# Raw-weight loads, preparing passes and first-pair score banks placed anew in a fused attention and two-layer kernel

## The diff under test

Several things are moved, with the same arithmetic. The first pair's scores of units 3 to 5 go to banks that are idle then and no longer wait for the maxima, and the memory part of pairs 0 to 3 goes to `m_bk`, so two of the transposes of probabilities (`turn_p` 0 and 1) come ahead of it; their copies move with them. The low parts of the first layer's output weights (`split_w2`) are spread over steps 5 and 6, and its products wait for them block by block. For the last six tiles, the passes that prepare the second layer (`add_x`, `split_xc`, `low_xc`, `add_w`, `split_wc`, `low_wc`, `split_w3`, `low_w3`) stand between a tile's own passes rather than behind them, and earlier. On the DMA queue, raw weights for columns 4 and 5 come ahead of blocks 2 to 11 of `w_out2`, and those for column 6 after four of them.

```diff
--- before.py
+++ after.py
@@ -193,11 +193,15 @@
-        def s_tile(tile):
+        def s_tile(g, tile):
             if tile == TAIL_TILE:
-                return s_bk[:, 0:2, 0:HALF]
+                return (s_bk if g else m_bk)[:, 0:2, 0:HALF]
             u = [tile in unit for unit in UNITS].index(True)
             at = 0 if tile == UNITS[u][0] else keys(UNITS[u][0])
+            if g == 0 and u > 2:
+                return (t_bk[0], t_bk[1], o_bk)[u - 3][:, at:at + keys(tile)]
             return s_bk[:, BANK[u], at:at + keys(tile)]
@@ -206,9 +210,15 @@
-        def memory_part(n):
+        def memory_part(g, n):
             tiles = (MAIN, ST - MAIN)[n]
-            return t_bk[n][:, 0:tiles * 2 * VC].rearrange("p (i h c) -> p i h c", i=tiles, h=2)
+            if g < M0 - 1:
+                o = (m_bk[:, 1, :], m_bk[:, 0, P:512])[n]
+            else:
+                o = t_bk[n]
+            return o[:, 0:tiles * 2 * VC].rearrange("p (i h c) -> p i h c", i=tiles, h=2)
@@ -375,7 +385,7 @@
         W2_HI_MID, W2_HI_END = {4: (0, 1)}, {4: (2, 3, 4), 5: (5, 6, 7)}
-        W2_LO_MEM, W2_LO_PHI = {5: (2, 3, 4)}, {4: (0, 1), 5: (5, 6, 7)}
+        W2_LO_PHI, W2_LO_TILE = {4: (0, 1)}, {5: (2, 3, 4), 6: (5, 6, 7)}
@@ -470,12 +480,15 @@
             sp.wait_ge(h_ready, TILES)
-            for n in range(1, NR + 1):
+            for n in range(1, NR + 3):
                 load_wc(n)
             sp.wait_ge(yt_ready, TILES)
-            for f in range(2, FB2):
+            for f in range(2, 6):
                 load_w3(f)
-            for n in range(NR + 1, STEPS):
+            load_wc(NR + 3)
+            for f in range(6, FB2):
+                load_w3(f)
+            for n in range(NR + 4, STEPS):
                 load_wc(n)
@@ -708,6 +721,8 @@
                     keep_both(g - 2)
+                if g:
+                    keep_pt(g - 1, 0)
                 for n in range(2, 6):
@@ -715,7 +730,6 @@
                 if g:
-                    keep_pt(g - 1, 0)
                     keep_pt(g - 1, 2)
@@ -779,38 +793,40 @@
             moe_square(t + 1, True)
-            moe_y(t, True)
+            split_xc(0, B11)
             moe_x(t + 3, x_done(t + 3))
             moe_exp(t + 2)
+            split_xc(0, B21)
+            moe_y(t, True)
             moe_square(t + 2)
-            act.wait_ge(yt_ok, CT)
             for i in range(t + 1, TILES):
...
                 if i + 2 < TILES:
+                    if i == t + 1:
+                        split_xc(0, T2)
+                    elif i == t + 2:
+                        split_wc(0, 0)
+                    elif i == t + 3:
+                        split_w3(1)
                     moe_exp(i + 2, even)
+                    if i == t + 1:
+                        split_xc(0, T3)
+                    elif i == t + 2:
+                        split_w3(0)
                     moe_square(i + 2, even)
+                    if i == t + 1:
+                        split_xc(0, T1)
+                        split_xc(0, B22)
+                        split_xc(0, T4)
+                    elif i == t + 2:
+                        split_wc(0, 1)
                 else:
...
                 moe_y(i, True)
-                if i == t + 1:
-                    split_xc(0, B11)
-                    split_xc(0, B21)
-                    split_xc(0, T2)
-                elif i == t + 2:
-                    split_xc(0, T3)
-                    split_xc(0, T1)
-                    split_xc(0, B22)
-                    split_xc(0, T4)
-                elif i == t + 3:
-                    split_w3(0)
-                    split_wc(0, 0)
-                    split_wc(0, 1)
-                elif i == t + 4:
-                    split_w3(1)
             for n in range(2, STEPS):
@@ -853,7 +869,7 @@
                         m = mask_tail[:, :].rearrange("p (a n) -> p a n", a=2)
-                    last = nc.vector.tensor_tensor_reduce(out=to, in0=s_tile(tile), in1=m, scale=-SCALE, scalar=3.0e38,
+                    last = nc.vector.tensor_tensor_reduce(out=to, in0=s_tile(g, tile), in1=m, scale=-SCALE, scalar=3.0e38,
                                                           op0=ALU.add, op1=ALU.min, accum_out=negmax[:, c:c + 1])
@@ -882,7 +898,7 @@
                 tiles = part.stop - part.start
-                o = memory_part(n)
+                o = memory_part(g, n)
                 dve.wait_ge(mem_ready, 2 * g + n + 1)
@@ -967,6 +983,7 @@
                     normalize(g - 1, 2)
+                    keep_pt(g - 1, 1)
                 unit_max(g, 2)
@@ -974,9 +991,6 @@
                         split_w1(c)
-                    for f in W2_LO_MEM.get(g, ()):
-                        split_w2(f)
-                    keep_pt(g - 1, 1)
                 unit_max(g, 4)
@@ -1004,24 +1018,26 @@
                 scale_memory(g - 1, 1)
-                for f in W2_LO_MEM.get(g, ()):
-                    split_w2(f)
                 if g < PAIRS:
...
                 keep_pt(g - 1, 1)
+                if g in W2_LO_TILE:
+                    split_w2(W2_LO_TILE[g][0])
                 moe_max(t)
                 keep_pt(g - 1, 3)
+                if g in W2_LO_TILE:
+                    split_w2(W2_LO_TILE[g][1])
                 moe_rows(t)
                 moe_stats(t)
+                if g in W2_LO_TILE:
+                    split_w2(W2_LO_TILE[g][2])
                 if g < PAIRS:
...
                 moe_norm(t)
-                for f in W2_LO_PHI.get(g, ()):
-                    split_w2(f)
@@ -1162,47 +1178,54 @@
-            def rows_and_norm(i, even):
-                moe_rows(i, even, True)
-                moe_stats(i)
-                moe_var(i)
-                moe_norm(i, even)
-            rows_and_norm(t + 1, True)
+            dve.wait_ge(x_ok, 2 * PAIRS)
+            dve.wait_ge(yt_ok, 2 * CT)
+            add_x(0, T1)
+            moe_rows(t + 1, True, True)
+            moe_stats(t + 1)
+            add_x(0, T3)
+            moe_var(t + 1)
+            moe_norm(t + 1, True)
+            add_x(0, T2)
+            add_x(0, T4)
             moe_max(t + 2)
-            rows_and_norm(t + 2, False)
+            low_xc(0, B11)
+            moe_rows(t + 2, False, True)
+            moe_stats(t + 2)
+            low_xc(0, B21)
+            moe_var(t + 2)
+            moe_norm(t + 2, False)
             for i in range(t + 1, TILES):
...
                     moe_max(i + 2, even)
-                    rows_and_norm(i + 2, even)
+                    if i == t + 1:
+                        low_xc(0, T2)
+                    elif i == t + 2:
+                        low_xc(0, T4)
+                    elif i == t + 3:
+                        low_w3(0)
+                    elif i == t + 4:
+                        low_w3(1)
+                    moe_rows(i + 2, even, True)
+                    moe_stats(i + 2)
+                    if i == t + 1:
+                        low_xc(0, T3)
+                    elif i == t + 2:
+                        add_w(0)
+                    elif i == t + 3:
+                        low_wc(0, 0)
+                    moe_var(i + 2)
+                    moe_norm(i + 2, even)
+                    if i == t + 1:
+                        low_xc(0, T1)
+                        low_xc(0, B22)
+                    elif i == t + 3:
+                        low_wc(0, 1)
                 else:
                     pair_step(i + 2 - TILES)
-                if i == t + 1:
-                    dve.wait_ge(yt_ok, 2 * CT)
-                    dve.wait_ge(x_ok, 2 * PAIRS)
-                    add_x(0, T1)
-                    add_x(0, T3)
-                    add_x(0, T2)
-                    add_x(0, T4)
-                elif i == t + 2:
-                    low_xc(0, B11)
-                    low_xc(0, B21)
-                    low_xc(0, T2)
-                    low_xc(0, T3)
-                elif i == t + 3:
-                    add_w(0)
-                    low_xc(0, T1)
-                    low_xc(0, B22)
-                    low_xc(0, T4)
-                elif i == t + 4:
-                    low_w3(0)
-                    low_wc(0, 0)
-                    low_wc(0, 1)
-                elif i == t + 5:
-                    low_w3(1)
             moe_store_x(TILES - 1)
@@ -1219,7 +1242,7 @@
                     a = i * P + c * D
-                    last = mm(s_tile(tile)[c * D:c * D + D, :], qkT[r, g % 2, 0, a:a + D], qkT[r, g % 2, 1, 0:keys(tile)],
+                    last = mm(s_tile(g, tile)[c * D:c * D + D, :], qkT[r, g % 2, 0, a:a + D], qkT[r, g % 2, 1, 0:keys(tile)],
                               start=True, stop=True, skip_group_check=True)
@@ -1228,7 +1251,9 @@
                     pe.wait_ge(k_in, 16 * g + 16)
-                    wait(pe, max_ok, NU * g)
+                    wait(pe, max_ok, NU * g if g > 1 else 2 * g)
+                elif g == 0:
+                    pass
                 elif n == 1:
@@ -1243,7 +1268,7 @@
                 else:
```

(19 more changed lines are left out.)

## The computation

```python
# q, k, v: [4, 8, 576, 64]; M_prev: [4, 8, 64, 64]; z_prev: [4, 8, 64]; beta: [8]
scores = scale * np.matmul(q, k.transpose(0, 1, 3, 2))      # causal, softmax -> a
local = np.matmul(a, v)
q_p = phi(q)                                                # where(x > 0, x, exp(x) - 1) + 1
mem_out = (q_p @ M_prev) / (q_p . z_prev + 1e-6)
attn = g * mem_out + (1 - g) * local                        # g = sigmoid(beta) of the head
x = attn as [2304, 512]
h = x @ w_in                                                # [512, 1024]
solu = h * softmax(h)
x = (layer_norm(solu) * g_ln) @ w_out                       # [1024, 512]
gate = sigmoid(x @ w_gate); val = x @ w_val                 # [512, 1536] each
out = (gate * val) @ w_out2                                 # [1536, 512]
```

## Baseline

| | before |
|---|---|
| time, median of 3 runs | 880.62 us (878.45 to 880.78) |
| profiled execution: its own time | 881.66 us |
| its span | 879.7 us |
| PE (TensorE matmul) busy | 842.2 us, 96% |
| DVE (VectorE) busy | 601.7 us, 68% |
| ACT (ScalarE) busy | 464.2 us, 53% |
| share of PE in the chain that ended last | 90% |

### Its profile

How to read it: one execution, slowest core, us unless ns; L and a number is a source line. 1 busy time by engine, 2 the same in 40 slices (tenths; PEclk the granted TensorE clock), 3 DMA queues, 4 the chain that set the end, 5 groups by cost and what they waited for, 6 DMA issues and landing times.

```text
span 879.7 us, 14380 instructions
## 1 busy us (share of the span) xinstructions
PE 842.2 (96%) x5224; PEld 700.8 (80%) x5224; DVE 601.7 (68%) x1464; ACT 464.2 (53%) x958; POOL 38.2 (4%) x47
## 2 busy tenths in 40 slices
PE   5888899999999999999989899999999999999998
PEld 2555577777777777877778799999999999999997
DVE  5788876667777766347682677778666668766654
ACT  4677666565655654345443344566444446444443
POOL 1000000010000000021100000000000000000000
PEclk9999999999999999999999999999999999999999
DMA  5142111110111100100104211113111112311101
GB/s 192 44 148 75 43 38 33 43 43 20 39 43 43 44 16 15 48 1 1 48 25 136 80 48 36 38 48 120 49 48 49 49 49 71 98 40 35 47 1 73
DMA packets 62166, 46.56 MB, mean 53 GB/s; under 512 B 6544, under 2 KB 52624, under 8 KB 62096
## 3 DMA queue, kind: packets, MB, share of 16 engines
q1 hardware_dynamic: 62096, 45.64, 17.0%
HBM read 40.91 MB, written 4.72 MB: 52 GB/s over the span
## 4 chain that ended last, share of the span: by engine, by line
PE 90%; DVE 5%; issue 2%; DMA 1%; ACT 1%; SPq 1%; POOL 0%; DVEq 0%; ACTq 0%
PE m_bk L1333 10%; PE tt_bk L1449 9%; PE tt_bk L1451 9%; PE tt_bk L1450 9%; PE s_bk L1356 7%; PE tt_bk L1270 5%; PE s_bk L1222 4%; PE o_bk L1356 4%; PE o_bk L1278 4%; PE s_bk L1501 3%; PE s_bk L1500 3%; PE s_bk L1502 3%; PE s_bk L1250 2%; PE s_bk L1333 2%; PE m_bk L1501 2%
## 5 line engine op out<-in xcount | busy, mean ns | idle before, releaser
L1449 PE MATMUL tt_bk<-xc_hi,wc_hi 128*128 128x384 f32 x476 | 160.1, 336 | 4.3 <-DVE c_u L1089 4.3
L1451 PE MATMUL tt_bk<-xc_hi,wc_lo 128*128 128x384 f32 x476 | 160.2, 337 | 0.0
L1450 PE MATMUL tt_bk<-xc_lo,wc_hi 128*128 128x384 f32 x476 | 160.0, 336 | 0.0
L551 ACT ACTIVATE p_nat<-p_nat,negmax 128x512 f32<-128x512 f32 (+2 forms) x144 | 83.1, 578 | 74.9 <-DVE negmax L856 74.9
L1073 DVE TENSOR_TENSOR wc_lo<-wc_raw,wc_hi 128x768 fp32r<-128x768 f32 x72 | 78.3, 1088 | 30.8 <-ACT wc_hi L616 30.8
L1449 PEld LDWEIGHTS tt_bk<-xc_hi,wc_hi 128*128 128x128 f32 x476 | 89.5, 188 | 10.8 <-DVE c_u L1089 4.6
L1450 PEld LDWEIGHTS tt_bk<-xc_lo,wc_hi 128*128 128x128 f32 x476 | 89.5, 188 | 6.1
L1451 PEld LDWEIGHTS tt_bk<-xc_hi,wc_lo 128*128 128x128 f32 x476 | 89.5, 188 | 0.0
L856 DVE CUSTOM_DVE_ANT_0 p_nat<-s_bk,mask 128x512 f32<-128x512 f32 (+3 forms) x128 | 56.5, 488 | 26.9 <-PE s_bk L1222 26.7
L1270 PE MATMUL tt_bk<-ident,p_nat 128*128 128x128 f32 x400 | 56.8, 280 | 9.5 <-DVE memo L894 5.4
L616 ACT CAST wc_hi<-wc_raw 128x768 fp32r<-128x768 f32 x72 | 64.5, 945 | 1.8 <-DVE wc_raw L1067 1.8
(11 more groups left out here) (198 smaller groups left out, 1800.2 us busy)
## 6 DMA issues: line engine op xcount, KB each, us to landing
wc_raw<-in_moe_w_val SPq DMA_DIRECT2D x36, 256.0 KB, 3.0
wc_raw<-in_moe_w_gate SPq DMA_DIRECT2D x36, 256.0 KB, 3.4
qkT<-in_q SPq DMA_DIRECT2D x16, 288.0 KB, 2.9
qkT<-in_k SPq DMA_DIRECT2D x16, 288.0 KB, 3.2
v_raw<-in_v SPq DMA_DIRECT2D x16, 256.0 KB, 2.7
out<-o_sb SPq DMA_DIRECT2D x15, 256.0 KB, 2.2
w_raw<-in_moe_w_out SPq DMA_DIRECT2D x12, 256.0 KB, 4.5
xT<-in_moe_w_in SPq DMA_DIRECT2D x1, 2048.0 KB, 8.8
```

Source lines behind the costliest of these rows:

```text
L551: nc.scalar.activation(p_tile(g, tile), p_tile(g, tile), ACT.Exp, bias=negmax[:, n:n + 1], scale=-1.0, accum_out=den[:, n:n + 1]).then_inc ...
L1449: mm(o, hi[:, k, c, :], xc_hi[:, j, c, :], start=start and c == 0, stop=False, skip_group_check=True)
L1450: mm(o, hi[:, k, c, :], xc_lo[:, j, c, :], start=False, stop=False, skip_group_check=True)
L1451: last = mm(o, lo[:, k, c, :], xc_hi[:, j, c, :], start=False, stop=c == 1, skip_group_check=True)
```

## A guess before measuring

TensorE was taken to bound the kernel, so gains come from closing its gaps or restoring its clock. The sum was written 880.6 - 4.3 - 1.25 - 2.4 - 2.7 + 0.6 = 869.95, say 870 us, range 866.5 to 875.

## On the chip

Faster: a run takes 1.4% less time than it did.

The kernel after takes 868.48 us (median of 4 runs, 866.78 to 869.41) against 880.7 us of before beside it: ratio 0.9863, 95% interval 0.9839 to 0.9887, about 12 us faster. A second measurement of the same kernel gave 866.32 us (median of 5 runs, 865.05 to 868.09) against 881.22 us, ratio 0.9842 (0.9824 to 0.9859), about 14 us faster. The profiled execution has a span of 867.4 us.

What follows compares the result with a forecast made beforehand.

Steps and rivals of the forecast that it cites:

- The gap before the fourth column's products: TensorE's largest gap, before the fourth column: earlier raw weights take off 4.3 us, plus 1.25 us for the clock.
- The 2.4 us before the first column, less 0.6 us for longer chains: Before the first column: low parts one tile earlier take 2.4 us off; passes lengthening a tile's chain are charged 0.6 us.
- The waits for the memory part: First pairs: own banks remove TensorE's 5.4 us wait before turning probabilities; with VectorE busy only half returns, 2.7 us.
- Nothing beyond it for the first pair's scores: First pair: its scores in own banks bring no gain beyond the memory part's 2.7 us.
- The strongest way to the slow side: Six tiles around 375 to 450 us: moved passes hold each back about 2.3 us, 14 us in all; about 884 us.

## Review

### Why the prediction was right

The forecast was 870 us in 866.5 to 875. The kernel took 868.48 us; measured again it took 866.32 us, just under the range. The gain of 12 to 14 us has two main causes. The largest single one is the order of the loads: raw weights of the fourth column no longer stood behind ten blocks of output weights, VectorE no longer waited 7.7 us for them, and TensorE's gap of 4.3 us closed. With the new order of loads alone the kernel took 876.13 us against 881.76 us, 5.5 us faster. The other is TensorE's clock in the first pairs. There the first pair's scores in own banks alone gave 4.7 us and the memory part's own banks alone 3.0 us. With both, the same 872 matmuls were done in 102.4 and 97.9 busy us, in two traces of the kernel after, and not in 106.0 us, while TensorE stayed idle for 18 us as before. The last tiles' passes alone gave 1.6 us. These parts add up to 14.8 us, beside 12.1 and 13.9 us measured for the whole; within their intervals no interaction shows.

- **The gap before the fourth column's products**, put at 4.3 us and 1.25 us for the clock behind it, 5.55 us: right in cause and size. The reading was that the named releaser, a sum of values, was itself late because VectorE had stood 7.7 us for raw weights queued behind ten blocks of output weights. Only the loads were moved, and 5.5 us came (4.1 to 6.8 by the interval). The clock's share isn't the same each time: with the old order of loads, gaps of 4.26, 3.86 and 3.84 us were followed by a drop at that place in their traces, gaps of 3.46 and 2.70 us weren't.
- **The 2.4 us before the first column, less 0.6 us for longer chains**, 1.8 us: the size was right, 1.6 us (0.5 to 2.7) with these passes moved alone. The way was only half seen. The prediction looked for the cost in the chain of maximum, exponential and products, but it came at the copy of the output product, which now stood behind up to three preparing passes on ScalarE: 5.0 us of new waits. Four small gaps (3.0 us together) closed besides the 2.4 us and made up for them. With that copy moved ahead of the passes the kernel after went from 866.32 to 864.57 us, a difference at the edge of the noise.
- **The waits for the memory part**, 5.4 us of which half was to come back, 2.7 us: right in size, 3.0 us alone (1.7 to 4.3), and 3.6 us slower when it alone was taken back from the kernel after. The mechanism was wrong, so the size was luck. With own banks for the memory part alone the 5.4 us of waits went, but those for ScalarE's copies rose from 3.8 to 7.3 us and those for maxima from 6.3 to 8.5 us, and TensorE was idle for 18.8 us up to pair 5, where before has 18.3. With the memory part alone put back in the kernel after it was idle for less, 16.0 us against 17.8 and 17.9, and the kernel was slower all the same, at a mean granted clock of 0.992 in every run against 0.996 to 1.0. Where the 3.0 us of the own memory banks alone come from stays open.
- **"Nothing beyond it for the first pair's scores"**: this step failed. They gave 4.7 us alone. The prediction read VectorE's 4.70 busy of 5 us and took the first pairs as bound by it; but TensorE ran them at half its rate. In the kernel before eight score products over 512 columns take 1.99 us at 16 us and 1.09 us at 33 us. With the first pair's scores in own banks TensorE's idle time up to pair 5 stayed at 18.6 us (18.3 before), and its busy time fell from 106.0 to 101.4 us. Filling TensorE's waits with useless transposes, with no bank moved, gave 3.5 us (1.8 to 5.2). The profile's line of the clock shows full speed throughout, and the gaps were the only thing that the prediction counted; the durations of equal instructions would have told it.
- **The strongest way to the slow side**, the moved passes holding back each of the last tiles by 2.3 us, didn't come: three of them waited, 1.56, 2.21 and 1.21 us, and other gaps closed.

That the total came so close is in part luck. The terms as listed add up to 870.55 us; the 869.95 written for them leaves out the 0.6 us. The missed 4.7 us would have put the sum at about 866 us, outside the range of 866.5 to 875. The second measurement, 866.32 us, is just there, and the first lay a little above it. Its profiled execution had three drops of the clock in the first 100 us (two of them at 22 to 28 and 66 to 72 us, each a granted clock of 0.72 over 6 us), which cost it 4.5 us: in another execution of the same program, without them, the span was 863.1 us and not 867.4 us. Why a drop follows a wait in one execution and not in another stays open. The move of the first layer's output weights' low parts shows no effect (868.1 us without it, with intervals of 4 us).

### What to carry to other kernels

Look behind the named releaser of a wait: ask what that instruction was waiting for, and if it is a load, look at what stands ahead of it in its queue. At the start of a kernel compare the durations of equal matmuls early and late; here an unbroken block of scores, written to idle banks as soon as their data had landed, gave 4.7 us. Before pricing a wait, compare the idle and the busy time of the whole stretch in both traces: here the 5.4 us of waits that were removed came back under other names, and the gain was all busy time. When passes are moved into a chain, check each engine's order for what now stands behind them, here one copy that cost 5.0 us of waits; and don't price a part of 3 us from two traces, since the same program's traces differed by 4.5 us.

### What the runs showed of the hardware beyond what was expected

- TensorE starts at its lower clock level, and the page of the profile doesn't show it: it gives a granted clock of 1.00 for 15 to 20 us of the kernel before, where eight products over 512 columns take 1.99 us, and 1.09 us at 33 us.
- When the clock rises differs by some 7 us for the same order of work: seven transposes took 0.95 us from 24.95 us on in one trace (higher level), while in the profile of before eighteen took 4.79 us from 25.27 us on, 0.27 us each (lower level), and the higher level came at 32 us. In every trace in which the first pair's scores ran unbroken or the waits were filled it had risen by 14 us, though it fell again for a while in some.
- The time of one program follows its mean granted clock. With the waits of the first pairs filled, its runs with a mean of 0.998 and 0.996 took 874.8 to 876.1 us, and those at 0.988 took 881.6 to 881.7 us, 6 us more for 0.8 to 1.0% less clock.
- Equal products can differ in busy time at the same granted clock. From the last pair to the first column TensorE was busy for 71.16 us before and 69.95 us after, with a granted clock of 1.00 in both; this made up 1.2 of the 1.6 us gained there. Why stays open.
